# The exponential's scale and bias take one input from PSUM and one from SBUF, and the row sums get their epsilon in a reduction

## The edit

Two constants are laid down at the start. `no_match` is a pair of PSUM columns, per score buffer, in the unused half of its second bank, set to NO_MATCH. `rsum` gets a second column beside each row sum, set to EPS.

`exp_at_of` then reads `no_match` from PSUM as its first tensor, `top[:, t % 2, 1:2]` as a per-row scalar from SBUF (before: an SBUF tensor, compared with a constant in the instruction), and `top` from SBUF as its second tensor, as before. The comparison is turned round (`is_gt` for `is_lt`), so the values are the same. `row_sums` becomes a reduction over the two columns in place of an addition of EPS. Streams and their order stay: DVE has three more memsets at the start, and the counts of `pw_done` grow by three.

```diff
-            rsum = sb("rsum", [P, 2, TILES], F32, a)
+            rsum = sb("rsum", [P, 2, TILES, 2], F32, a)
+        no_match = [psum[:, 2 * k + 1, SEQ - 512:SEQ - 510] for k in range(2)]
...
-                               accum_out=rsum[:, (t // 6) % 2, t % 6:t % 6 + 1]).then_inc(exp_done, 1)
+                               accum_out=rsum[:, (t // 6) % 2, t % 6, 0:1]).then_inc(exp_done, 1)
...
+            for k in range(2):
+                dve.memset(no_match[k], NO_MATCH).then_inc(pw_done, 1)
+            dve.memset(rsum[:, :, :, 1:2], EPS).then_inc(pw_done, 1)
...
-            dve.wait_ge(pw_done, 2)
+            dve.wait_ge(pw_done, 5)
...
-                dve.scalar_tensor_tensor(exp_at[:, t % 2], top[:, t % 2, 1:2].broadcast_to([P, 2]), NO_MATCH,
-                                         top[:, t % 2], ALU.is_lt, ALU.mult).then_inc(exp_at_done, 1)
+                dve.scalar_tensor_tensor(exp_at[:, t % 2], no_match[t % 2], top[:, t % 2, 1:2],
+                                         top[:, t % 2], ALU.is_gt, ALU.mult).then_inc(exp_at_done, 1)
...
-                dve.tensor_scalar(rsum_e[:, par, :], rsum[:, par, :], EPS, None,
-                                  ALU.add).then_inc(rsum_done, 1)
+                dve.tensor_reduce(rsum_e[:, par, :], rsum[:, par], AX.X, ALU.add).then_inc(rsum_done, 1)
...
-            pe.wait_ge(pw_done, 12)
+            pe.wait_ge(pw_done, 15)
```

## The program it belongs to

```python
q_bucket, k_bucket = ...                       # 6 sign bits of q @ proj and of k @ proj
mask = q_bucket[:, :, :, None] == k_bucket[:, :, None, :]
scores = scale * np.matmul(q, k.transpose(0, 1, 3, 2))
scores = np.where(mask, scores, -1e9)
scores = scores - np.max(scores, axis=-1, keepdims=True)
attn = np.exp(scores)
attn = attn / (np.sum(attn, axis=-1, keepdims=True) + 1e-9)
out = np.matmul(attn, v)
# then x @ w_in, relu, square, scale and bias, @ w_out; (x @ w1) * (x @ w2) @ w3 @ w_out2
```

## The kernel as it stood

| | us |
|---|---|
| median of 3 runs | 827.48 (823.5 to 832.21) |
| the profiled execution, whole | 830.12 |
| its span, first to last instruction | 828.3 |
| PE busy | 776.8 |
| DVE busy | 492.2 |
| ACT busy | 372.7 |
| POOL busy | 238.6 |

### Its profile

The page is one execution under the profiler, slowest core; times in us unless marked ns, Lnnn a source line. Parts: engine busy times, 40 slices in busy tenths (PEclk is TensorE's granted clock), DMA queues, the critical chain, the costliest instruction groups (busy, mean ns, idle before and its releaser), DMA issues.

```text
span 828.3 us, 11229 instructions
## 1 busy us (share of the span) xinstructions
PE 776.8 (94%) x3680; PEld 628.4 (76%) x3680; DVE 492.2 (59%) x806; ACT 372.7 (45%) x686; POOL 238.6 (29%) x150
## 2 busy tenths in 40 slices
PE   3999898898887978999999999999999999999998
PEld 2787676676666767888888888888887888888886
DVE  4799999999988981137656656656567210220220
ACT  2787887877777882244232323213243211221121
POOL 3346464545546465465211202202022000000000
PEclk9999999999998999999999999999999999999999
DMA  6353333334342212224101101001010000001001
GB/s 148 68 118 70 74 77 81 69 78 98 79 117 59 60 61 90 98 77 153 51 2 51 51 1 51 27 24 51 1 51 1 1 26 26 1 13 39 0 0 51
DMA packets 17680, 45.37 MB, mean 55 GB/s; under 512 B 4946, under 2 KB 6994, under 8 KB 17650
## 3 DMA queue, kind: packets, MB, share of 16 engines
q1 hardware_dynamic: 17650, 44.99, 19.7%
HBM read 37.75 MB, written 3.19 MB: 49 GB/s over the span
## 4 chain that ended last, share of the span: by engine, by line
PE 66%; DVE 17%; issue 7%; ACT 4%; DMA 3%; POOL 1%; SPq 1%; DVEq 1%; ACTq 0%; POOLq 0%
PE psum L984 51%; PE psum L1071 8%; DVE top L742 6%; DVE pt_lo L756 6%; DVE exp_at L749 2%; PE psum L925 2%; PE psum L938 2%; ACT prob L524 2%; ACT pt_hi L540 1%; PE psum L914 1%; DVE x_lo L861 1%; PE psum L908 1%; DVE o_sum L779 1%; DMA stage<-in_w_out 1%; DMA raw<-in_qk 1%
## 5 line engine op out<-in xcount | busy, mean ns | idle before, releaser
L524 ACT ACTIVATE prob<-psum,exp_at 128x768 f32<-128x768 f32 x96 | 95.6, 996 | 38.1 <-DVE exp_at L749 37.8
L756 DVE TENSOR_TENSOR pt_lo<-psum,pt_hi 128x384 fp32r<-128x384 f32 x192 | 98.0, 549 | 12.5 <-ACT pt_hi L540 10.5
L925 PE MATMUL psum<-ident,prob 128*128 128x128 f32 x576 | 88.8, 287 | 16.0 <-DVE pt_lo L756 15.3
L540 ACT ACTIVATE pt_hi<-psum 128x384 fp32r<-128x384 f32 x192 | 84.1, 489 | 24.2 <-PE psum L925 22.5
L925 PEld LDWEIGHTS psum<-ident,prob 128*128 128x128 f32 x576 | 67.3, 144 | 36.3 <-DVE pt_lo L756 26.5
L742 DVE TENSOR_REDUCE top<-psum 128x1 f32<-128x768 f32 x96 | 90.9, 947 | 4.8 <-PE psum L914 4.6
L984 PE MATMUL psum<-x_hi,w_c 128*128 128x512 f32 (+1 forms) x288 | 90.6, 396 | 0.0
L984 PE MATMUL psum<-x_hi,w_b 128*128 128x512 f32 (+1 forms) x288 | 90.6, 396 | 0.0
L632 ACT ACTIVATE relu<-psum 128x512 f32<-128x512 f32 x48 | 28.5, 596 | 137.5 <-PE psum L984 137.5
L884 DVE TENSOR_TENSOR ab<-psum,a_sb 128x512 f32<-128x512 f32 x24 | 16.6, 692 | 121.3 <-ACT a_sb L682 121.3
L838 DVE SCALAR_TENSOR_TENSOR relu<-psum,relu 128x512 f32<-128x512 f32 x48 | 33.1, 690 | 87.7 <-ACT relu L632 82.6
(11 more groups left out here) (89 smaller groups left out, 1515.2 us busy)
## 6 DMA issues: line engine op xcount, KB each, us to landing
raw<-in_qk SPq DMA_DIRECT2D x30, 384.0 KB, 5.3
stage<-in_w_out SPq DMA_DIRECT2D x12, 512.0 KB, 3.3
stage<-in_w3t SPq DMA_DIRECT2D x8, 512.0 KB, 3.9
stage<-in_w_in SPq DMA_DIRECT2D x8, 512.0 KB, 3.2
stage<-in_w SPq DMA_DIRECT2D x8, 512.0 KB, 3.2
raw_v<-in_v SPq DMA_DIRECT2D x16, 192.0 KB, 2.7
qm<-both_hi SPq DMA_DIRECT2D x16, 192.0 KB, 2.7
r_sb<-r_rows SPq DMA_DIRECT2D x16, 192.0 KB, 5.4
```

The lines of the kernel that those rows point to most:

```text
L524: act.activation(prob[:, t % 3], score[t % 2], ACT.Exp, bias=exp_at[:, t % 2, 1:2], scale=exp_at[:, t % 2, 0:1], accum_out=rsum[:, (t // 6 ...
L540: act.activation(pt_hi[:, u % 2, 3 * part:3 * part + 3, (t % 3) * P:(t % 3 + 1) * P], turned[part].rearrange("p (j q) -> p j q", j=3), ACT ...
L756: dve.tensor_tensor(pt_lo[at], turned[part].rearrange("p (j q) -> p j q", j=3), pt_hi[at].bitcast(F32), ALU.subtract).then_inc(pt_lo_done, 1)
L925: tr = pe.transpose(turned[part][:, j * P:(j + 1) * P], prob[:, t % 3, blk * P:(blk + 1) * P], ident[:, :])
```

## Measured

Run time went down by 3.0%.

The changed kernel takes 802.75 us (median of 4 runs, 801.51 to 804.04) against 828.09 us of the kernel before in the same comparison (823.5 to 832.21). The ratio is 0.970, with a 95% interval of 0.964 to 0.975. The forecast was 803 us, range 792 to 814.

What follows compares the result with a forecast made beforehand. DVE, stalled behind POOL, was taken as nearest to its limit in the attention. Five loop pairs gave minus 20.9 us, the start 0, the last stretch minus 5.1: 830.1 becomes 804, set at 803 us for the median, range 792 to 814.

Steps and rivals of the forecast that it cites:

- The stall goes: In the attention, no `exp_at` waits for POOL; at stake 6.2 us a loop pair, 7.8 in the last stretch.
- a per-row scalar counts as an SBUF input: Rival at `exp_at`: every stall stays and the scalar's time comes on top, 839 us; chance 0.09, including 0.05 slower by over 1%.
- The scalar's price: Each `exp_at` takes 0.10 us more for its per-row scalar, bounds 0.07 to 0.13, 96 times.
- The odd half: Loop half-pair after an odd head's `k_lo`: stays 16.85 us, held by POOL instructions and the sums' trip through DRAM.
- The even half: Other half of a loop pair: DVE-bound, 18.42 us becomes 15.15 without stalls, plus 0.6 for the scalar.
- The other stretches: Outside the five loop pairs: 0 before 54.16 us, minus 5.1 in the last stretch, nothing behind the attention.
- Everything comes back: Rival: the odd half is no limit, the scalar is free, 36 + 1.06 us of stalls go: 793 us, chance 0.11.
- ACT and PE become the bound: Rival in the loop: engine peaks in different steps don't level out, a pair takes 34 us: 812 us, chance 0.20.

Runs made afterwards that it cites:

- the chain cut, on POOL or on SP: Changed kernel with `v_lo` ahead of the `x_of` that waits for the sums (POOL), 794.49 us; or with sums read back before the Q and K load (SP), 793.48 us.

## Looking back

### Why the prediction was right

**The stall goes.** Right, and shown. The first tensor's place alone switches it (830.84 with it in SBUF, 802.75 in PSUM), and no `exp_at` is long. The rival that a per-row scalar counts as an SBUF input is refuted. The rule that I took from the Trainium skill (SBUF — State Buffer, § Who interferes with whom) agrees with the four forms of `exp_at` run here, if a per-row scalar isn't counted: two SBUF tensors stretched with the scalar (up to 2269 ns) and without (2331), one of each didn't with it (221 at most) or without (163). The addition of `row_sums` reads one SBUF tensor and stretches all the same. The rule excepts the two-port modes, and no run here tells in which mode that addition ran. I also read too little into its row: of 16 it stretched twice, not once, the second time to only 209 ns, at 53.88 us under a `q_lo` that ended at 54.06.

**The scalar's price.** 0.10 us was taken, 0.07 to 0.13 as bounds. Measured 219 - 159 = 60 ns, below the lower bound, and nothing of it reached the end (802.47 without it). The bound came from halving 131 ns, a difference between two other instructions. The size was the smaller error. The 1.4 us before 54.16, the 0.6 us a pair and the 1.5 us at the end were charged to a path that DVE no longer bounded.

**The odd half.** 16.85 us was forecast from one half of a pair in which PE waited for `v_lo`. The five after measure 17.09, 16.71, 16.88, 16.77 and 16.97. This was the step that kept the forecast from giving back all of the stall. With the chain cut, on POOL or on SP, these halves take 15.6 to 16.1 us, so it was a bound.

**The even half.** Here the step failed in its reason. It said that "the chain is some 1.6 us shorter" in this half and that DVE bounds it, 15.15 + 0.6 = 15.75. The five after are 16.84, 16.19, 15.90, 16.15 and 16.06. What bounds it is POOL's own queue, which I had followed to `v_lo` and no further: POOL takes up the sums 8.5 us behind the start of `k_lo`, then `x_of`, `v_lo`, `scale_q`, `x_of`, `q_lo` and the next `k_lo` stand in a row, 7.55 us. With the chain cut this half takes 15.5 us, which is near the forecast but isn't what this change gives. The pair came out at 32.8 to 33.9 in place of 32.6, and the gain of five pairs at 18.3 in place of 20.9.

**The other stretches.** Before 54.16: 1.9 in place of 0. At the end: 7.3 in place of 5.1; three quarters of 8.9 us of stalls are 6.6, so the share was about right and the scalar was charged where it cost nothing. Behind the attention 1.1 in place of 0. These errors, 5.2 us too little, outweigh the 2.6 us too much in the pairs: 28.6 us of span in place of 26.0. Of the 5.2 us, the first and the last part, 3.0, can't be put down to the change. The `k_lo` that starts at 54.16 before and at 52.29 after starts at 52.80 us in the run with the reduction alone, which keeps the stalls of `exp_at`, and between 51.7 and 54.1 in the runs without them. From the start of the last `o_sum` to the end it is 513.2 us before and 512.0 after, and 512.0 as well in two runs that keep the stalls (the reduction alone, the constant in SBUF). The medians moved by 25.3, since the profiled execution before lay 2.0 us above the median and the one after 1.2 below. The forecast's 803 against 802.75 is thus partly luck: a pair taken too short, a scalar charged for nothing and scatter between executions cancel.

**The other rivals.** "Everything comes back" would have been 793. That time needs the chain cut as well, 794.49 or 793.48; this change alone doesn't give it. "ACT and PE become the bound" at 34 us a pair is wrong by level: with the chain cut, the engines run a pair in 31.5. PE's 32.7 busy us, which spoke for that rival, were no floor.

### What to carry to other kernels

Look at the longest of an instruction, not at its median alone: two numbers a row that take 0.16 us at best and 2.3 at worst, beside another engine's work of the same end, are a stall, and where one tensor lies (PSUM or SBUF) can be the whole cure. Then ask what the freed engine will wait for, and follow that chain to its end, around the whole queue of each engine on it: here one cut of it was worth 8 to 9 us after the change, and a gain of 2 us or a loss of 3 before it. An instruction's own price counts only on the engine that bounds: 60 ns, 96 times, cost about 4 us with the stalls and nothing without. Moves that failed on a kernel are worth another try when its bound has changed.

### What the runs showed of the hardware

A `scalar_tensor_tensor` over two columns took 159 ns with one tensor in PSUM and one in SBUF, and 219 ns with a per-row scalar from SBUF besides: 60 ns for one scalar. With both tensors in SBUF, and the scalar, it ranged from 220 to 2269 ns beside the same POOL work. An addition of a constant over six columns in SBUF stretched to 1214 ns beside POOL's work, and over six strided ones to 1226; a reduction over 12 columns, also in SBUF, stayed at 152 to 156, though 8 of 16 overlapped a POOL instruction. The broadcast read of the sums from DRAM was used 3.4 us after its issue when it stood ahead of the load of Q and K in the queue, and 5.7 us when it stood right behind it.
